# Value tiles of 128 and 80 rows, and the first weights loaded and split behind the loop over pairs

**Profile.** The page is one execution under the profiler, slowest core; times in us unless marked ns, Lnnn a source line. Parts: engine busy times, 40 slices in busy tenths (PEclk is TensorE's granted clock), DMA queues, the critical chain, the costliest instruction groups (busy, mean ns, idle before and its releaser), DMA issues.

```text
span 1080.4 us, 13963 instructions
## 1 busy us (share of the span) xinstructions
PE 1024.5 (95%) x5574; PEld 892.9 (83%) x5574; DVE 360.0 (33%) x620; ACT 313.8 (29%) x856; POOL 172.4 (16%) x127
## 2 busy tenths in 40 slices
PE   6288987999999999999999999999999999999998
PEld 4276765888888888889999988888888888999998
DVE  4099877211311131121131142233223222322322
ACT  3378666432211121121123341121112111211211
POOL 4055556543000000000004541000000000000000
PEclk7589787999999999999999999999999999999999
DMA  5344443530200020001032340002002000200000
GB/s 167 105 154 163 147 159 110 187 108 30 78 1 1 1 68 0 0 29 40 1 116 98 117 156 1 1 1 78 1 1 64 4 0 0 69 1 1 31 1 30
DMA packets 22186, 62.59 MB, mean 58 GB/s; under 512 B 1504, under 2 KB 5600, under 8 KB 22144
## 3 DMA queue, kind: packets, MB, share of 16 engines
q1 hardware_dynamic: 22144, 62.00, 17.1%
HBM read 47.84 MB, written 14.16 MB: 57 GB/s over the span
## 4 chain that ended last, share of the span: by engine, by line
PE 85%; DVE 5%; DMA 5%; SPq 2%; issue 1%; ACT 0%; DVEq 0%; ACTq 0%
PE ps L812 18%; PE ps L813 18%; PE ps L814 18%; PE ps L831 9%; PE ps L833 9%; PE ps L832 9%; DMA qk_in<-in_qk_t 3%; DMA w_raw<-in_weights 2%; DVE p_loc L533 1%; SPq L190 1%; DVE p_pool L538 1%; SPq L187 1%; PE ps L737 1%; DVE top L496 1%; PE ps L707 1%
## 5 line engine op out<-in xcount | busy, mean ns | idle before, releaser
L812 PE MATMUL ps<-x_hi,w_slot 128*128 128x512 f32 (+1 forms) x952 | 349.5, 367 | 1.8 <-DVE x_lo L585 1.8
L813 PE MATMUL ps<-x_lo,w_slot 128*128 128x512 f32 (+1 forms) x952 | 349.3, 367 | 0.0
L814 PE MATMUL ps<-x_hi,w_slot 128*128 128x512 f32 (+1 forms) x952 | 349.3, 367 | 0.0
L629 DVE TENSOR_TENSOR prod<-ps,sig 128x512 f32<-128x512 f32 (+1 forms) x120 | 76.6, 638 | 378.0 <-PE ps L814 357.4
L812 PEld LDWEIGHTS ps<-x_hi,w_slot 128*128 128x128 f32 x952 | 178.7, 188 | 24.6 <-DVE x_lo L585 2.2
L814 PEld LDWEIGHTS ps<-x_hi,w_slot 128*128 128x128 f32 x952 | 178.7, 188 | 22.1
L813 PEld LDWEIGHTS ps<-x_lo,w_slot 128*128 128x128 f32 x952 | 178.7, 188 | 22.1
L831 PE MATMUL ps<-h_hi,w_slot 128*128 128x512 f32 (+1 forms) x480 | 176.4, 367 | 0.0
L833 PE MATMUL ps<-h_hi,w_slot 128*128 128x512 f32 (+1 forms) x480 | 176.2, 367 | 0.0
L832 PE MATMUL ps<-h_lo,w_slot 128*128 128x512 f32 (+1 forms) x480 | 176.2, 367 | 0.0
L442 ACT ACTIVATE sig<-ps 128x512 f32<-128x512 f32 (+1 forms) x120 | 66.7, 556 | 356.4 <-PE ps L814 356.3
(11 more groups left out here) (76 smaller groups left out, 659.8 us busy)
## 6 DMA issues: line engine op xcount, KB each, us to landing
w_raw<-in_weights SPq DMA_DIRECT2D x24, 768.0 KB, 4.4
qk_in<-in_qk_t SPq DMA_DIRECT2D x16, 576.0 KB, 15.3
x_raw<-activations SPq DMA_DIRECT2D x6, 1024.0 KB, 6.9
vw_in<-in_v_win SPq DMA_DIRECT2D x16, 305.0 KB
vp_in<-in_v_pool SPq DMA_DIRECT2D x16, 288.0 KB
activations<-x_out SPq DMA_DIRECT2D x16, 288.0 KB, 8.1
activations<-y_out SPq DMA_DIRECT2D x3, 1024.0 KB, 5.1
x_raw<-activations SPq DMA_DIRECT2D x4, 768.0 KB, 6.7
```

Source lines behind the costliest of these rows:

```text
L629: nc.vector.tensor_tensor(prod[:, f % 2, 0:n], value, sig[:, 0:n], ALU.mult).then_inc(prod_done, 1)
L812: nc.tensor.matmul(ps[:, bank, 0:n], w[:, 0, :], x_hi[:, c, 0:n], start=(c == 0), stop=False)
L813: nc.tensor.matmul(ps[:, bank, 0:n], w[:, 0, :], x_lo[:, c, 0:n], start=False, stop=False)
L814: last = nc.tensor.matmul(ps[:, bank, 0:n], w[:, 1, :], x_hi[:, c, 0:n], start=False, stop=(c == DC - 1))
```

**Timings so far.**

- time, median of 3 runs: 1084.77 us (1081.71 to 1085.23)
- profiled execution, its span: 1082.15 us, 1080.4 us
- busy in the span: PE 1024.5, PEld 892.9, DVE 360.0, ACT 313.8, POOL 172.4 us
- 30 to 80 us, of 50: PE 31.04, DVE 26.30, ACT 27.99, POOL 14.83; granted clock 0.67
- 80 to 130 us, of 50: PE 41.89, DVE 44.66, ACT 38.04, POOL 29.22; granted clock 0.84
- 190 to 250 us, of 60: PE 60.00, DVE 13.80, ACT 22.06, POOL 28.79; granted clock 1.00
- median from issue to landing: weights 4.4 us (768 KB), qk_in 15.3 us (576 KB), x_out stores 8.1 us (288 KB)
- value loads, per unit: vw_in 305 KB in 122 rows, vp_in 288 KB in 72 rows
- p_pool product on VectorE, at 49.55 us: 0.75 us

**Computes.**

```python
def _attn_ref(q, k, v):                      # (4, 8, 576, 64) each
    factor = 4; Sd = S // factor; scale = 1.0 / np.sqrt(D)
    q_d, k_d, v_d = (t.reshape(B, H, Sd, factor, D).mean(axis=3) for t in (q, k, v))
    out_up = np.repeat(sm_attn(q_d, k_d, v_d), factor, axis=2)      # softmax attention on 144 pooled rows
    mask = np.abs(pos[:, None] - pos[None, :]) < factor             # band of 7
    scores = np.where(mask, scale * np.matmul(q, k.transpose(0, 1, 3, 2)), -1000000000.0)
    ...
    return (out_up + np.matmul(attn, v)).astype(np.float32)

def reference(**kwargs):
    x = attn_out.transpose(0, 2, 1, 3).reshape(B * S, H * D)        # 2304 tokens x 512
    x = _moe_ref(x, ...)          # (sigmoid(x @ w_gate) * (x @ w_val)) @ w_out, width 1536
    return _moe2_ref(x, ...)      # the same with silu for sigmoid
```

**Patch.** The two value tiles get 128 partitions for 122 and 80 for 72; the host fills the added rows with zeros, they are transferred, and compute reads only the old rows. The loads of weight blocks 0 and 1 move from ahead of SyncE's loop to behind it, just before the load of the first token tile; ScalarE's split of block 0 moves from ahead of its loop to behind the last unit's exponentials, just before the split of the first token tile.

```diff
@@ -35,6 +35,8 @@
 ROUNDS = UNITS // AHEAD
 LAST_SKIP = QB * (BLOCKS - 1) - Q0[-1]
 QT = SD // 2
+V_ROWS = 128
+VP_ROWS = 80
 
 
 FULL = BLOCKS - 1
@@ -102,8 +104,8 @@
                 return sb(name, shape, dt, att)
 
             qk_in = ab("qk_in", [P, AHEAD, 2, SEQ])
-            vw_in = ab("vw_in", [KB, AHEAD, BLOCKS, P])
-            vp_in = ab("vp_in", [QT, AHEAD, 2, POOLED, P])
+            vw_in = ab("vw_in", [V_ROWS, AHEAD, BLOCKS, P])
+            vp_in = ab("vp_in", [VP_ROWS, AHEAD, 2, POOLED, P])
             qk_sum = ab("qk_sum", [P, 2, 2, SD])
             v_sum = ab("v_sum", [QT, 2, 2, P])
             p_loc = ab("p_loc", [QB, 2, LG, KB])
@@ -245,8 +247,6 @@
                 load_qk(u, u)
                 load_v(u - 1, u - 1)
             load_v(AHEAD - 1, AHEAD - 1)
-            load_weights(0)
-            load_weights(1)
 
             with sp.Fori(0, BATCH - 1) as b:
                 for c in range(DC):
@@ -255,6 +255,8 @@
                     store_unit(u, b, c, c % 2)
                     load_v(u + AHEAD, c)
 
+            load_weights(0)
+            load_weights(1)
             for par in range(2):
                 sp.wait_ge(x_stored[par], 16 * DC // 2)
             load_x(0)
@@ -302,7 +304,7 @@
             def pool_v(h, i, first=False):
 
                 u, slot, rounds, par = AHEAD * h + i, i % AHEAD, h + i // AHEAD, i % 2
-                v4 = vp_in[:, slot]
+                v4 = vp_in[0:QT, slot]
                 pool.wait_ge(v_in[slot], 32 * (rounds + 1))
                 if not first:
                     pool.wait_ge(combined, u - 1)
@@ -416,13 +418,13 @@
                                  ACT.Copy).then_inc(const_ready, 1)
             exps_full(0, 0)
             unit(0, 0, before=False)
-            split_hi(0)
             with act_e.Fori(0, UNITS // 2 - 1) as h:
                 unit(2 * h + 1, 1)
                 unit(2 * h + 2, 0)
 
             u = UNITS - 1
             unit(u, 1, after=False)
+            split_hi(0)
             act_e.wait_ge(x_in, 16)
             for c in range(DC):
                 x_split_hi(0, c)
@@ -735,7 +737,7 @@
                 for blk in range(FULL):
                     for a in range(2):
                         last = nc.tensor.matmul(ps[HD * a:HD * (a + 1), OUT_BANK[0], QB * blk:QB * (blk + 1)],
-                                                vw_in[:, slot, blk, HD * a:HD * (a + 1)],
+                                                vw_in[0:KB, slot, blk, HD * a:HD * (a + 1)],
                                                 pt_loc[:, local_group(a, blk), :], start=True, stop=True)
                 last.then_inc(weighed, 1)
 
@@ -744,7 +746,7 @@
                 pe.wait_ge(pt_ready, 4 * (u + 1))
                 for a in range(2):
                     nc.tensor.matmul(ps[HD * a:HD * (a + 1), OUT_BANK[1], 0:QB - LAST_SKIP],
-                                     vw_in[:, slot, FULL, HD * a:HD * (a + 1)],
+                                     vw_in[0:KB, slot, FULL, HD * a:HD * (a + 1)],
                                      pt_loc[:, local_group(a, FULL), LAST_SKIP:QB], start=True, stop=True)
                 pe.wait_ge(v_pooled, u + 1)
                 for n in range(2):
@@ -883,8 +885,10 @@
         return np.ascontiguousarray(a.transpose(0, 1, 3, 2).reshape(UNITS, P, SEQ))
 
     by_unit = v.reshape(BATCH, DC, 2, SEQ, HD).transpose(0, 1, 3, 2, 4).reshape(UNITS, SEQ, P)
-    windows = np.stack([by_unit[:, k0:k0 + KB, :] for k0 in K0], axis=2).reshape(UNITS, KB, BLOCKS * P)
-    pooled = by_unit.reshape(UNITS, 2, QT, POOLED, P).transpose(0, 2, 1, 3, 4).reshape(UNITS, QT, 2 * POOLED * P)
+    windows = np.zeros((UNITS, V_ROWS, BLOCKS * P), np.float32)
+    windows[:, :KB] = np.stack([by_unit[:, k0:k0 + KB, :] for k0 in K0], axis=2).reshape(UNITS, KB, BLOCKS * P)
+    pooled = np.zeros((UNITS, VP_ROWS, 2 * POOLED * P), np.float32)
+    pooled[:, :QT] = by_unit.reshape(UNITS, 2, QT, POOLED, P).transpose(0, 2, 1, 3, 4).reshape(UNITS, QT, -1)
     row, col = np.arange(QB)[:, None], np.arange(KB)[None, :]
     mask = np.stack([np.where(abs(row + OFFSETS[m] - col) < POOLED, 0.0, NEG) for m in MASK_OF], axis=1)
 
@@ -900,8 +904,8 @@
     constants[:, :P] = np.eye(P)
     constants[:QB, P:] = mask.reshape(QB, -1)
     return {
-        "qk_t": np.concatenate([per_unit(q), per_unit(k)], axis=2), "v_win": np.ascontiguousarray(windows),
-        "v_pool": np.ascontiguousarray(pooled), "constants": constants,
+        "qk_t": np.concatenate([per_unit(q), per_unit(k)], axis=2), "v_win": windows,
+        "v_pool": pooled, "constants": constants,
         "weights": np.ascontiguousarray(weights),
     }
```

**Forecast.** The loop over pairs was taken as the bound, with only the first 190 us able to move. 1084.8 - 25.6 (stall) - 9.3 (pace) - 3.9 + 4.9 (turn) = 1050.9 us; predicted 1051, range 1043 to 1065 with 8 in 10.

**Effect.** The kernel now needs 2.6% less time.

The kernel after takes 1056.07 us (1054.99 to 1058.87, 4 runs) against 1085.0 us, a ratio of 0.9736 with a 95% interval of 0.9697 to 0.9774: 29 us less. The profiled execution took 1055.85 us with a span of 1054.1 us.

A forecast was written before the change was run, and what follows sets the result against it.

The forecast's parts named there:

- both 122 and 72 rows to divide badly over 16 engines: Value transfers ahead of qk_in: row counts 122 and 72 inferred to divide badly over 16 engines, 128 and 80 well.
- The stall at the split: ScalarE's split of the first weights, before the loop: the 24.11 us wait and 1.49 us split leave the path, 25.6 us.
- The pace of the loop: Pairs 4 to 12, paced by qk_in transfers: with faster transfers they keep 8.2 us a pair and 9.3 us go.
- The turn to the layers: After the loop: 3.9 us go from VectorE's p_pool product; splits before x_hi and x_lo bring 4.9 us back.
- The way to the other side: Loop over pairs: transfers get no faster, the stall becomes qk_in waits, 4.9 us added, about 1090 us; slower given 0.02.

**Why the prediction was right, and where a step of it was wrong.**

The forecast was 1051 us, faster, within 1043 to 1065; measured were 1056.07 us against 1085.0 us, 29 us less. Direction and range held; the split of the gain among its causes did not. In the profiled executions 27.7 us of the gain were there when unit 0, the first pair of heads, was done (its output at 28.21 instead of 55.92 us).

- The main cause. Before, a value window of 122 rows was carried by two of the 16 DMA engines: 51 GB/s at 12.8% of them. Everything behind it in the queue was late, above all the first weights, for which ScalarE, and with it every engine, waited 24.11 us. SyncE itself was held by the loads: it issued the first weights at 23.79 us. With both value tiles padded and nothing moved it issued them at 8.14 us, the wait was 3.25 us, and the kernel took 1059.37 us. With the rows alone changed to 126 and 72, the load and split moved, it took 1056.23 us, as with 128 and 80; with 127 rows one engine carried the window at 26 GB/s and the kernel took 1169.71 us. So the divisors of the row count decide (122 has none up to 16 but 1 and 2, 127 none but 1, while 126 has 14), and not the bytes or being a multiple of 16; the padding of the windows is the larger part of the change, and the padding of the pooled values from 72 to 80 rows brings nothing that was measured. The prediction took both 122 and 72 rows to divide badly over 16 engines; that held for 122 alone. The Trainium skill, DMA: Bandwidth & Descriptors, section Why a DMA increments its semaphore by 16 and not by 1, says that a transfer uses the largest number of engines up to 16 that divides the slowest dimension on both sides, and that 127 partitions go to one engine. By that rule 122 gives 2, 126 gives 14 and 72 gives 12, and the traces agree where they show it, with 12.8% and 6.4%. The counts of 14 and 12 are not shown singly, only that these loads are fast.

- The stall at the split (25.6 us by the prediction, ascribed to moving the load and the split behind the loop). Unit 0's output came 27.7 us earlier, so the size held. What failed is the attribution: the wait was taken for the price of the place in ScalarE's order alone. The move alone, with 122 and 72 rows, did bring unit 0 to 28.30 us, but the slow queue then made TensorE and GpSimd wait for q and k and 15 us were left (1068.63 us); the padding alone brought unit 0 to 36.93 us and the kernel 24.5 us. On top of the padding the move is worth 3.3 us by the medians, with intervals of the ratios that overlap (0.9738 to 0.9786 and 0.9697 to 0.9774), so its worth there is not settled.

- The pace of the loop (9.3 us, from 9.4 to 8.2 us a unit between units 4 and 12). This is the term that was wrong. The transfers got faster, as forecast, q and k from 15.3 to 5.2 us, but this stretch gained only 2.5 us, and the stretch from unit 0 to 4 lost 2.1. The 8.2 us were the mean of the first four units before, 8.7, 8.8, 7.9 and 7.6 us; in the last two GpSimd waited 2.02 and 3.44 us for q and k, and added at other moments. Once its inputs are there in time it adds just while VectorE forms its two products, which then take 0.93 and 1.48 us instead of 0.41 and 0.75. The usual unit takes 8.75 us, and with two of GpSimd's three additions of q and k left out 7.5 us and the kernel 1036.71 us. The 9.4 us were no pace either: six of those eight units took 8.3 us on average and two took 12.3 and 12.9. After the change two still took 10.3 and 10.1 us, with TensorE busy throughout at a granted clock of 0.61 and 0.50. Of the 6.8 us that are missing from the 9.3, about 4.1 are eight units at 8.75 instead of 8.24 us, and 2.8 are these two. A gain in the transfers was turned into a new wait of VectorE behind GpSimd.

- The mechanism of that wait. A row of GpSimd begins at 51.41 us and ends at 52.40; the product beside it begins at 51.52 and ends at 53.00, that is 0.60 us after GpSimd, and it takes 0.75 us alone. By these figures about 0.15 us of its work was done before GpSimd ended. The product of 4.67 us in the kernel before is alike: it ended at 174.63 us, 0.61 us after GpSimd's split of the first weights (170.59 to 174.02 us). The Trainium skill, SBUF — State Buffer, section Who interferes with whom, says that a VectorE instruction with two inputs in SBUF contends with a GpSimd instruction that reads SBUF, and calls the shared port pair an exclusive lock. These rows agree. Which of the two has to wait they do not settle, as the product of 4.67 us began at 169.96 us, ahead of the split that it waited out.

- The turn to the layers (3.9 us gone, 4.9 back, +1.0 net). Both parts were there: from unit 12's output to that of unit 13 it took 7.5 us in place of 12.0, and later TensorE waited 3.28 us for the low part of the tokens, behind the split of the first weights on GpSimd. GpSimd's work for that low part took 6.48 us, where it took 4.99 us before. The net from unit 12's output to TensorE without a gap was +0.2 us by the two profiled executions.

- The way to the other side (slow transfers turn the removed stall into waits for q and k, about 1090 us) is what the move alone shows in kind, with single waits for q and k of 7.1 and 7.7 us, but not in size: it still won 15 us.

**What to carry to other kernels.**

Look at the row counts of the tiles that are loaded before looking at where the loads stand: here 122 rows kept 14 of 16 DMA engines idle and 127 rows 15, what was behind such a load was delayed, and the victim in the profile was another tile. A wait for a transfer in one engine's order has two parents, its place and the queue ahead of it, and a run with each alone tells how much they share. Do not take the pace of a loop from a stretch in which one engine was starved; when its inputs come in time it may collide with the one that sets the pace.

**What was not expected of the hardware.**

- One row less, 127 for 128, made the kernel 113.6 us slower: one engine at 26 GB/s.
- A slow load also stops the issuing engine. With 127 rows the issue of the following load of q and k held SyncE for 13.3 us, against 0.33 us for this issue in the kernel after. An estimate of 12 us a unit, from the rate of one engine alone, had left that out; the stores were 16.0 us apart. With 122 rows SyncE was held 8.5, 7.2 and 7.7 us at single places in the first 32 us, the last time while it issued the first two weight blocks.
- VectorE's product of 576 columns took 0.75 us alone and 1.48 beside GpSimd, though each engine worked on tiles of its own.
